# Recurrent attention and two mixers on one core: one block, and the first token-mixing step placed in attention's drain

## What was changed

All three parts share one block. Batch 0 of xT, and the first two parts of the mixing weights, are loaded while attention's last pairs are computed. In attention's drain TensorE turns x and makes theta for steps 0 and 1; ScalarE and VectorE make the angles and z of step 0 ahead of the flag's branch. The engines then read the flag; the general path, if it runs, ends by making that work again from the new xT ("redo"). The rest of the mixer follows. Both runs of warming matmuls are gone. SBUF is laid out by hand: some attention buffers lie in the unused tail of the mixer's weights, and the gated network has two staging buffers for weights instead of three, in that space too.

```diff
-            def load_weights(p, b):
+            def load_first(p, b):
                 if last_pair(p):
-                    for at, n in WB_EARLY:
-                        sp.dma_start(w_raw[:, at:at + n], wB[:, at:at + n]).then_inc(wb_in, 16)
+                    sp.dma_start(w_raw[:, W_THETA:W_MIX], wB[:, W_THETA:W_MIX]).then_inc(w_in, 16)
+                    for c in x_out:
+                        sp.wait_ge(c.h, 32 * 3)
+                    m["first"]()
 
...
-            pipeline(sp, [(load_f, 0), (load_rest, 1), (load_weights, 1), (store, 5)], 5, 2 * UNROLL)
+            pipeline(sp, [(load_f, 0), (load_rest, 1), (load_first, 1), (store, 5)], 5, 2 * UNROLL)
...
-            pipeline(act, [(neg_logs, 1), (keys_out, 3), (decays, 2), (growths, 2), (scores_copy, 3), (chunk_ends, 2), (theta_hi, 3), (y_out(0), 4), (y_out(1), 4)])
...
+            def first_x(p, b):
+                if last_pair(p):
+                    m["first_x"]()
+
+            def first_angles(p, b):
+                if last_pair(p):
+                    act.wait_ge(const_ready, 7)
+                    m["first_angles"]()
+
+            pipeline(act, [(neg_logs, 1), (keys_out, 3), (decays, 2), (growths, 2), (scores_copy, 3), (chunk_ends, 2), (theta_hi, 2),
+                           (first_x, 3), (first_angles, 4), (y_out(0), 4), (y_out(1), 4)])
+            m["first_z"]()
...
+            m["first_z"]()
...
-            pipeline(pe, [(turn, 3), (scores(0), 3), (scores(1), 3), (attended(0), 4), (attended(1), 4), (states, 3),
-                          (carried(0), 4), (carried(1), 4), (turn_tops, 4)])
-            last = Step(None, 1, PAIRS - 1)
-
-            pe.wait_ge(a_masked.h, a_masked.at(last, 1))
-            pe.wait_ge(wb_hi, 1)
-            keep_warm(pe, att_ps[0], w_hi, 8)
+            def first_theta(p, b):
+                if last_pair(p):
+                    pe.wait_ge(a_masked.h, a_masked.at(p, 2))
+                    pe.wait_ge(wb_lo, 1)
+                    m["first_theta"](0)
+
+            pipeline(pe, [(turn, 3), (scores(0), 3), (scores(1), 3), (first_theta, 4), (attended(0), 4), (attended(1), 4), (states, 3),
+                          (carried(0), 4), (carried(1), 4), (turn_tops, 3)])
+            m["first_theta"](1)
 
         @block.vector
         def _(dve):
...
-            pipeline(dve, [(sums, 2), (scores_out(0), 3), (scores_out(1), 3), (keep_in_range, 0), (scale_queries, 2), (scale_keys, 2), (state_sums, 3), (row_tops, 2), (theta_lo, 3)])
-            dve.wait_ge(wb_lo, 1)
-
+            def first_x(p, b):
+                if last_pair(p):
+                    m["first_x"]()
+
+            pipeline(dve, [(sums, 2), (scores_out(0), 3), (scores_out(1), 3), (theta_lo, 3), (keep_in_range, 0), (scale_queries, 2),
+                           (scale_keys, 2), (state_sums, 3), (row_tops, 2), (first_x, 3)])
             dve.wait_ge(tops_turned, 1)
             dve.tensor_reduce(top[0:1, :], kt_ps_[0:1, 0:ROWS], mybir.AxisListType.X, ALU.max).then_inc(top_found, 1)
             dve.wait_ge(top_found, 1)
             dve.tensor_scalar(flag[:, :], top[0:1, :], SUM_MAX, None, ALU.is_gt).then_inc(flag_ready, 1)
-
+            m["first_z"]()
+
+        last = Step(None, 1, PAIRS - 1)
+        return {"a_out": (a_out.h, a_out.at(last, 2)), "a_sb": (a_sb.h, a_sb.at(last, 2)), "y_ps": (y_ps.h, y_ps.at(last, 2)),
...
@@ attention_any_decay @@
...
-        block = ctx.enter_context(nc.Block())
+        def settled(eng):
+
+
+            for name in ("y_sbd", "a_sb", "x_out0", "x_out1"):
+                eng.wait_ge(*attended[name])
+            mixer["settled"](eng)
...
             with sp.If(sp.value_load(flag[0:1, 0:1], min_val=0, max_val=1) > 0):
+                settled(sp)
...
+                mixer["sync"](sp)["redo"]()
...
@@ batches @@
...
+def batches(eng, stages, lead, begun=0):
...
+    steps(None, range(begun, lead), True)
...
@@ token_mix @@
...
+            def load_early():
+
+                load(0)(FIRST)
+                load(1)(FIRST)
+                for n in range(2):
+                    sp.dma_start(w_raw[:, weights(n)], wB[:, weights(n)]).then_inc(wb_late[n], 16)
+
+            def redo():
+                for th in range(2):
+                    sp.dma_start(half_of_tokens(xt, th), rows(FIRST)[:, :, th * HALF:(th + 1) * HALF]).then_inc(redone, 16)
+                sp.wait_ge(redone, REDO_ALL)
+
             def load_weights(b):
                 if first(b):
                     for n in range(2, ST + 1):
-                        if n >= 4:
-                            sp.wait_ge(wb_late[n % 2], 16 * (n // 2 - 1))
+                        sp.wait_ge(wb_late[n % 2], 16 * (n // 2))
                         sp.dma_start(w_raw[:, weights(n)], wB[:, weights(n)]).then_inc(wb_late[n % 2], 16)
 
-            batches(sp, [(load(0), 0)] + [(store(g), 2) for g in range(3)] + [(load(1), 0), (load_weights, 0), (load_x2, 1)]
-                    + [(store(g), 2) for g in range(3, GROUPS)]
-                    + [(load_residual, 1), (load_w_in, 1)], 2)
-            sp.wait_ge(mix_done.h, mix_done.at(Step(None, 1, BATCH - 1), GROUPS))
-
-        @block.gpsimd
-        def _(pool):
-            pool.memset(half_pi[:, :], HALF_PI).then_inc(const_ready, 1)
-            pool.memset(eps[:, :], EPS).then_inc(const_ready, 1)
-            pool.memset(ident[:, :], 1.0).then_inc(const_ready, 1)
-            pool.wait_ge(const_ready, 3)
-            pool.affine_select(out=ident[:, :], in_=ident[:, :], compare_op=ALU.is_equal, fill=0.0, base=0,
-                               pattern=[[1, 128]], channel_multiplier=-1).then_inc(const_ready, 1)
...
+            def first_x():
+                x_hi(0)(FIRST)
+                act.preload_act_table(ACT.Sin)
+
+            def first_angles():
+                weights_up(0)(FIRST)
+                xn_out(0)(FIRST)
+                to_turns(0)(FIRST)
+                trigs(0)(FIRST)
+
+            def first_z():
+                z_up(0)(FIRST)
+
...
+            def rest(stored):
+                xn_out(1)(FIRST)
+                to_turns(1)(FIRST)
+                trigs(1)(FIRST)
+                xn_out(2)(FIRST)
+                x_hi(1)(FIRST)
+                weights_up(1)(FIRST)
+                for at in stored:
+                    act.wait_ge(*at)
+                batches(act, [
+                    (z_up(1), 1), (to_turns(2), 1), (u_up(0), 2), (u_up(1), 2), (trigs(2), 1), (xn_out(3), 1), (weights_up(2), 1), (w_in_up(0), 1),
...
+            def first_theta(s):
+                turn(s)(FIRST)
+                theta(s)(FIRST)
...
+            def rest(banks_free):
+                for at in banks_free:
+                    pe.wait_ge(*at)
+                turn(2)(FIRST)
...
-            keep_warm(pe, mix_ps[0], w_hi, 12).then_inc(warmed, 1)
-            pe.wait_ge(const_ready, 4)
-
-            pe.wait_ge(warmed, 1)
...
+            def first_x():
+                x_lo(0)(FIRST)
+
+            def first_z():
+                weights_down(0)(FIRST)
+                reduce(0)(FIRST)
+                multiply(0)(FIRST)
+                z_down(0)(FIRST)
...
+            def rest():
+                reduce(1)(FIRST)
+                multiply(1)(FIRST)
+                x_lo(1)(FIRST)
+                weights_down(1)(FIRST)
...
@@ gated_net @@
...
-        STAGES = 3
-        stage = sb("wc_stage", [128, PART], STAGES)
...
+        STAGES = len(stage)
...
+            sp.wait_ge(x2_done.h, x2_done.at(Step(None, 1, BATCH - 1), GROUPS))
...
@@ attention_and_mixers @@
...
+        tail_hi = Region(nc, w_hi_at + 4 * EARLY_COLS)
+        tail_lo = Region(nc, w_lo_at + 4 * EARLY_COLS)
+        STAGE_AT = VN_AT + ST * FH
+        stage = [t for at in (w_hi_at, w_lo_at) for t in Region(nc, at + 4 * STAGE_AT).take(f"wc_stage{at}_", [128, PART])]
...
-        gated_net(nc, sems, block, gates, mixed, waits_passed, w_hi, w_lo, in_hi, in_lo, xt, xt_hi, xt_lo, eps, wC, bias, x2T, out)
+        attended = attention(nc, sems, block, mixer, waits_passed, consts, flag, flag_ready, w_hi, w_lo, w_raw, theta_in, wb_hi, wb_lo, wB,
+                             main, tail_hi, tail_lo, qT, kT, fT, vC, xT)
+        attention_any_decay(nc, sems, block, mixer, attended, waits_passed, flag, flag_ready, qT, kT, fT, vC, xT)
+
+        @block.sync
+        def _(sp):
+            sp.wait_ge(*attended["x_out0"])
+            sp.wait_ge(*attended["x_out1"])
+            sp.wait_ge(*attended["y_ps"])
+            mixer["sync"](sp)["rest"]()
+
+        @block.scalar
+        def _(act):
+            mixer["scalar"](act)["rest"]([attended["x_out0"], attended["x_out1"]])
+
+        @block.tensor
+        def _(pe):
+            mixer["tensor"](pe)["rest"]([attended["a_out"], attended["y_sbd"]])
+
+        @block.vector
+        def _(dve):
```

More of the change, by code:

```diff
@@ L78, in split_lo, with __init__, take @@
     return dve.tensor_tensor(lo, x, hi.bitcast(F32), ALU.subtract)
+class Region:
+    def __init__(self, nc, at):
```

(108 more changed lines are left out.)

236 lines of the change are left out of this document (140 added, 96 removed).

## The program it belongs to

```python
def _attn_ref(q, k, v, f_logit):
    f = 1.0 / (1.0 + np.exp(-f_logit))
    for t in range(S):
        state = f[:, :, t, :, None] * state + np.einsum('bhd,bhe->bhde', k[:, :, t], v[:, :, t])
        y[:, :, t] = np.einsum('bhd,bhde->bhe', q[:, :, t], state)
...
def _moe_ref(x, w_theta, w_tok_r, w_tok_i, w_ch):      # x: (4, 768, 384)
    theta = x @ w_theta
    zr, zi = x * np.cos(theta), x * np.sin(theta)
    y = np.einsum('ts,bsd->btd', w_tok_r, zr) + np.einsum('ts,bsd->btd', w_tok_i, zi)
    u = x + y
    return u + np.maximum(u @ w_ch, 0.0)
...
def _moe2_ref(x, w_in, w_spatial, b_spatial, w_out):
    h = np.maximum(x @ w_in, 0.0)
    u, v = h[..., :512], h[..., 512:]
    v_n = (v - mean(v)) / np.sqrt(var(v) + 1e-06)
    v_s = np.einsum('ts,bsd->btd', w_spatial, v_n) + b_spatial[None, :, None]
    return (u * v_s) @ w_out
```

## Baseline

| | before |
|---|---|
| median of 3 runs | 628.8 us (628.77 to 629.49) |
| profiled execution, its time | 627.2 us |
| its span | 625.5 us |
| TensorE busy | 586.2 us (94%) |
| VectorE busy | 366.8 us (59%) |
| ScalarE busy | 290.5 us (46%) |
| granted TensorE clock, mean | 0.989 |
| TensorE busy in 20 to 120 us | 88.46 us of 100 |
| TensorE busy in 120 to 140 us | 13.15 us of 20, clock 0.67 |

### Profiler output for the unedited kernel

The page is one execution under the profiler, slowest core; times in us unless marked ns, Lnnn a source line. Parts: engine busy times, 40 slices in busy tenths (PEclk is TensorE's granted clock), DMA queues, the critical chain, the costliest instruction groups (busy, mean ns, idle before and its releaser), DMA issues.

```text
span 625.5 us, 11964 instructions
## 1 busy us (share of the span) xinstructions
PE 586.2 (94%) x4246; PEld 563.3 (90%) x4246; DVE 366.8 (59%) x614; ACT 290.5 (46%) x509; POOL 35.6 (6%) x68
## 2 busy tenths in 40 slices
PE   0999999479999899999999999999999999999998
PEld 0888889469999899999999999898999899989997
DVE  6899998157768545844674547576235623572151
ACT  5699998235646324532552325623431443143112
POOL 2233332000000000000000000000000000000000
PEclk9999999879999999999999999999999999999999
DMA  8879997290501123013003314520040001000102
GB/s 185 198 223 252 259 246 255 77 318 1 215 2 37 39 68 114 21 63 94 19 14 113 102 51 163 166 76 0 14 136 5 0 13 63 0 0 22 56 0 77
DMA packets 31547, 58.77 MB, mean 94 GB/s; under 512 B 3728, under 2 KB 23184, under 8 KB 31504
## 3 DMA queue, kind: packets, MB, share of 16 engines
q1 hardware_dynamic: 31504, 58.21, 30.9%
HBM read 44.04 MB, written 14.16 MB: 93 GB/s over the span
## 4 chain that ended last, share of the span: by engine, by line
PE 64%; DVE 3%; issue 2%; ACT 1%; DVEq 0%; ACTq 0%
PE mix_ps L998 18%; PE gate_ps L998 16%; PE ringc L998 11%; PE small_ps L998 10%; PE theta_bank L998 9%; PE small_ps L1337 1%; DVE stats L1844 1%; DVE w_lo L78 0%; DVE z_lo L78 0%; ACT v L1694 0%; DVE vn L1862 0%; ACT z_hi L73 0%; DVE ang L1456 0%; DVE ang L1453 0%; DVE z L1472 0%
## 5 line engine op out<-in xcount | busy, mean ns | idle before, releaser
L998 PE MATMUL mix_ps<-w_hi,z_hi 128*128 128x384 f32 x288 | 99.3, 345 | 2.2 <-DVE z_lo L78 2.2
L998 PE MATMUL mix_ps<-w_lo,z_hi 128*128 128x384 f32 x288 | 97.2, 338 | 0.0
L998 PE MATMUL mix_ps<-w_hi,z_lo 128*128 128x384 f32 x288 | 97.2, 338 | 0.0
L998 PE MATMUL gate_ps<-w_hi 128*128 128x384 f32 x192 | 64.2, 335 | 0.5 <-issue 0.5
L998 PE MATMUL gate_ps<-w_hi,w_lo 128*128 128x384 f32 x192 | 64.2, 334 | 0.0
L998 PE MATMUL gate_ps<-w_lo,w_hi 128*128 128x384 f32 x192 | 64.2, 334 | 0.0
L998 PEld LDWEIGHTS mix_ps<-w_hi,z_hi 128*128 128x128 f32 x288 | 54.1, 188 | 3.4 <-issue 3.0
L998 PEld LDWEIGHTS mix_ps<-w_lo,z_hi 128*128 128x128 f32 x288 | 54.2, 188 | 0.0
L998 PEld LDWEIGHTS mix_ps<-w_hi,z_lo 128*128 128x128 f32 x288 | 54.1, 188 | 0.0
L73 ACT ACTIVATE g_hi<-gate 128x384 fp32r<-128x384 f32 x32 | 16.8, 526 | 75.9 <-DVE gate L1894 75.9
L1890 DVE TENSOR_TENSOR gate<-gate_ps,b_all 128x384 f32<-128x384 f32 x32 | 17.8, 557 | 57.0 <-PE gate_ps L998 56.6
(11 more groups left out here) (169 smaller groups left out, 1427.5 us busy)
## 6 DMA issues: line engine op xcount, KB each, us to landing
f_raw<-in_fT_dram SPq DMA_DIRECT2D x32, 144.0 KB, 3.6
k_raw<-in_kT_dram SPq DMA_DIRECT2D x32, 144.0 KB, 3.1
q_raw<-in_qT_dram SPq DMA_DIRECT2D x32, 144.0 KB, 3.6
v_raw<-in_vC_dram SPq DMA_DIRECT2D x16, 288.0 KB, 4.2
xT<-y_sb SPq DMA_DIRECT2D x32, 144.0 KB, 3.4
w_raw<-in_wB_dram SPq DMA_DIRECT2D x6, 768.0 KB, 6.3
xt<-xT SPq DMA_DIRECT2D x8, 576.0 KB, 3.9
u<-xT SPq DMA_DIRECT2D x8, 576.0 KB, 5.0
```

Of the source, the lines that this page charges most:

```text
L998: done = pe.matmul(out, a, b, start=(first and n == 0), stop=(last and n == len(terms) - 1))
```

## A guess before measuring

The prediction took a chain of waits with TensorE mostly idle, between attention and mixing, as the bound. Its sum was 628.8 - 14 (earlier mixing) + 1.7 (half clock) = 616.5 us, range 612.5 to 621.

## Measured

Run time went down by 1.1%.

The changed kernel takes 620.94 us (median of 7 runs, 619.17 to 623.53), the kernel before 628.77 us beside it. The ratio is 0.9891 with a 95% interval of 0.9861 to 0.9921: about 7 to 8 us faster, where 12.3 were forecast.

The account below looks back on a forecast made before the run.

Parts of the forecast that it names:

- a gain of 14 us at the start of mixing: First mixing product, before at 138.31 us: to start between 122.5 and 126, 12 to 16 us earlier; 14 in the sum.
- 1.7 us for the clock: Gap left before mixing: TensorE's clock probably drops, real products run at half clock, 1 to 2 us back; 1.7 summed.
- another cost at the same place: Between attention and mixing: a value load and a jump would stay of the 8.1 us, estimated at 3 to 6 us.
- The step that failed: Gated network's spatial products: two staging buffers instead of three may cost up to 1 us.
- The second step that failed: Attention's drain: two turns and thetas on TensorE, some 2.1 us a step, with about 1 us waiting for the split.
- The third step that failed: After z's split at about 120.5 us: a value load and a jump remain, 3 to 6 us, before mixing begins.
- most of the 8.1 us was the ends and starts of blocks: Flag write (113.37 us) to GpSimd's memset (121.47): block ends and starts leave the path; 3 to 6 of 8.1 us stay.
- The worth of the work in the drain: Attention's drain: theta and step 0's angles done there, so z is split by about 120.5 us; no separate gain given.
- The 4.18 us of warming matmuls: Between attention and mixing: 4.18 us of warming matmuls would leave the path.
- Everything later is bound by TensorE: After mixing starts: TensorE, busy throughout from 140 us, bounds the rest; up to 1 us possible for two staging buffers.

Follow-up runs that it names:

- second profile: The changed kernel run once more, with nothing altered: 620.83 us, ratio 0.9871; its profiled run has a span of 621.1 us.

## Review

### Why the prediction missed the size

The forecast was 616.5 us (612.5 to 621): a gain of 14 us at the start of mixing less 1.7 us for the clock, so 12.3 us. Measured were 620.94 us, 0.9891 of the kernel before, a gain of 7.8 us. The direction was right. The main cause of the measured outcome: in its first profile the kernel gained 14.4 us up to the start of mixing and still had 13.2 us just ahead of the first spatial product, but lost 4.9 us there, because the gated network's weights had two staging buffers instead of three. With a third buffer alone the kernel took 614.93 us, a gain of 12.3 us on the kernel before on that chip. A second loss, of about 6 us in attention's drain, is as large. It does not show in the forecast's miss, and that is luck: the forecast had put another cost at the same place, which did not come.

- The step that failed: "the two staging buffers instead of three may cost up to 1 us". The mechanism was named, mis-sized, and left out of the sum. It was weighed against TensorE being busy there, not against when the fifth weight part could be asked for. The first spatial product needs five parts of the weights. The fifth load waited until the third part was split, was asked for at 382.63 us and was ready at 388.45, while TensorE stood from 384.5 to 388.56. That is 4.05 us against 0.55 before, and nine products at half clock behind it lost 1.4 us more.
- The second step that failed: the sum had about 1 us of waiting in the drain, for a split. What TensorE waited for was another thing. The early loads (3.3 MB; 2.16 MB before) stood in the one queue ahead of the stores of xT, and the stores landed 9.4 us after their issue (7.1 us before). So ScalarE could not reuse its output buffer, and TensorE stood 3.48 us (5.50 in a second profile). Step 0's theta was done at 116.2 us, forecast 112.7, and its z was split at 123.7, forecast 120.5. With the store issued first and the weights spread out the kernel took 614.82 us, 6.1 us less. In the kernel before ScalarE already waited 1.16 us for such a store and TensorE did not; its own order mended gave 1.7 us (ratio 0.9978, interval to 0.9996).
- The third step that failed hid the second. Of the gap of 8.1 us between the blocks a value load and a jump were to stay, 3 to 6 us, so that mixing would begin 2 to 5.5 us behind z's split. It began 0.25 us behind it: the value load and the branch run beside step 0's chain. TensorE's gap of 2.7 us ahead of mixing is a wait for ScalarE; with both losses mended it was 3.3 us, and still 2.9 us with the general path and its branch left out. What that path did cost was a stall of 1.4 to 2.0 us behind the first mixing product, and 2.2 us of the whole time (606.94 us against 609.14). Mixing was forecast between 122.5 and 126 us and began at 123.93 only because the late store and the branch that cost little cancelled; in the second profile it began at 128.12, and with both losses mended at 119.46.
- That most of the 8.1 us was the ends and starts of blocks was read rightly. With the three blocks put back the changed kernel took 626.92 us, 6.0 more, and ScalarE's gap was 6.80 us instead of 0.31.
- The worth of the work in the drain was read rightly in kind. With all of it moved behind the branch the kernel took 627.2 us, 6.3 more.
- The 4.18 us of warming matmuls were said to leave the path. Most of that was not on it: before the change they ran while batch 0 was being loaded, which landed at 126.00 us, 0.6 us before they ended.
- The clock was mis-sized too: 1.7 us forecast, for one gap. There were three. In the first profile 18 products from 126.39 us on start 0.32 us apart instead of 0.17 (2.7 us), the nine first spatial ones lose 1.4 us, and 24 of attention take 2.80 instead of 1.52 us (1.3 us): 5.4 us in all. Two of the three gaps are those of the two losses above, and went with them.
- "Everything later is bound by TensorE" held but for that one gap at 384 us; it was enough.

With both losses mended the kernel took 609.14 us, 11.8 us less than the changed one and 19.7 less than the kernel before: without them the lead itself was worth more than forecast, 18.9 us at the start of mixing. What remains unplaced is about 1 us of the third buffer's gain, what the stall behind the first mixing product consists of, and whether products ahead of the branch help (608.32 us against 609.14, within the noise).

### What to carry to other kernels

When loads are pulled forward into a stage that still stores, look at what stands behind them in the queue: a store that lands late holds an output buffer, the buffer holds a copy, and the copy holds the matmuls. When a buffer count is cut to make room, work out for the last piece that the next stage needs when its load can be issued, through every split before it; an idle transfer queue and a busy TensorE say nothing about that. Give each new gap of TensorE two prices, the gap and the products at half clock behind it. And compare the lead over the old kernel at several points of the timeline: a start that comes when it was forecast can still be two errors that cancel.

### What the runs showed of the hardware

- The ends and starts of two blocks cost ScalarE 6.5 us where it had work on both sides (a gap of 6.80 us, against 0.31 us in one block); by an estimate from these two numbers, about 3 us each. A branch that is not taken into its body left ScalarE no more than that 0.31 us idle.
- On TensorE the same branch left 2.75 us idle between the last product and the first of 12 that were put right behind it, and part of that was a wait for ScalarE. A second stall of 1.3 to 2.0 us followed three to five products later, in which only instruction packets moved (seen in the changed kernel, 124 to 126.4 us, and with both losses mended); it was gone when the general path was left out. By the Trainium skill's "Runtime: NRT & Kernel Launch", section "Instruction fetch mechanics", a taken branch to a target outside what has been read ahead forces a fetch before execution can go on. The traces fit that, with 1.73 us in one kernel and none in its twin without the path, but do not prove it: with 8 products put ahead of the branch the stall was gone too, though the branch and the instruction packets were still there.
- Products of 384 columns start 0.32 us apart at the granted clock 0.50 and 0.17 at 1.00. By the Trainium skill's "TensorE: Matmul & The Clock Gate", section "Wait — 56ns, not 53.3ns?", products start their columns divided by 1.2 GHz apart when cold: an estimate of 0.320 us for 384 columns, and the trace agrees.
- Stores of 144 KB each took 9.4 us to land (median of four) behind 3.3 MB of loads of the same queue and 7.1 us behind 2.16 MB, against 3.7 us over the kernel.
